# Squares of the powers summed by an accumulating transfer inside SBUF, with all four instruction orders of the first stage rewritten

**Trace summary.** The page is one execution under the profiler, slowest core; times in us unless marked ns, Lnnn a source line. Parts: engine busy times, 40 slices in busy tenths (PEclk is TensorE's granted clock), DMA queues, the critical chain, the costliest instruction groups (busy, mean ns, idle before and its releaser), DMA issues.

```text
span 1118.6 us, 15456 instructions
## 1 busy us (share of the span) xinstructions
PE 1012.4 (91%) x5972; PEld 912.3 (82%) x5972; DVE 680.3 (61%) x1291; ACT 516.7 (46%) x831; POOL 41.5 (4%) x41
## 2 busy tenths in 40 slices
PE   0067599999999999999999999999999999999997
PEld 0066498999899998999999988888888888888886
DVE  5989989999899989994333653423324224233221
ACT  5524476585757566564445753323233223232211
POOL 0000000000000000000000116000000000000000
PEclk9998699999999999999999999999999999999999
DMA  4574562717555364544212522010010100000000
GB/s 170 151 214 135 169 192 80 238 44 216 145 151 174 116 189 122 149 126 125 88 43 71 163 92 72 1 57 1 1 57 0 42 14 0 29 1 1 29 1 30
...
## 3 DMA queue, kind: packets, MB, share of 16 engines
...
## 4 chain that ended last, share of the span: by engine, by line
PE 58%; DVE 3%; ACT 2%; DMA 2%; issue 1%; POOL 0%; ACTq 0%; DVEq 0%
PE s_val L1481 13%; PE s_gate L1481 13%; PE s_acc L1462 13%; PE f_acc L454 7%; PE f_up L445 7%; PE f_turn L995 1%; DMA f_up_stage<-w_val 1%; DMA f_big<-aP 1%; PE f_turn L1026 1%; PE f_turn L1013 1%; PE f_turn L1009 1%; PE s_sum L1403 0%; DMA f_wrk<-f_wrk 0%; ACT f_ramp L680 0%; PE f_turn L979 0%
## 5 line engine op out<-in xcount | busy, mean ns | idle before, releaser
L1433 DVE TENSOR_TENSOR s_silu<-s_silu,s_val 128x512 f32<-128x512 f32 x72 | 49.4, 686 | 234.2 <-PE s_val L1481 234.2
L445 PE MATMUL f_up<-f_x_hi,f_wi_hi 128*128 128x384 f32 x384 | 131.5, 342 | 18.6 <-DVE f_x_lo L905 18.6
L454 PE MATMUL f_acc<-f_g_hi,f_wo_hi 128*128 128x384 f32 x384 | 135.6, 353 | 9.2 <-DVE f_g_lo L915 9.1
L445 PE MATMUL f_up<-f_x_hi,f_wi_lo 128*128 128x384 f32 x384 | 129.3, 337 | 0.0
L445 PE MATMUL f_up<-f_x_lo,f_wi_hi 128*128 128x384 f32 x384 | 129.2, 336 | 0.0
L454 PE MATMUL f_acc<-f_g_hi,f_wo_lo 128*128 128x384 f32 x384 | 129.1, 336 | 0.0
L454 PE MATMUL f_acc<-f_g_lo,f_wo_hi 128*128 128x384 f32 x384 | 128.9, 336 | 0.0
L680 ACT ACTIVATE f_ramp<-f_up,f_consts 128x384 f32<-128x384 f32 x128 | 73.6, 575 | 99.0 <-PE f_up L445 95.3
L1411 ACT ACTIVATE s_g_hi<-s_silu 128x512 fp32r<-128x512 f32 x72 | 45.5, 632 | 158.9 <-DVE s_silu L1433 158.9
L910 DVE SCALAR_TENSOR_TENSOR f_ramp<-f_ramp,f_up 128x384 f32<-128x384 f32 x128 | 70.0, 548 | 66.1 <-ACT f_ramp L683 66.0
L1409 ACT ACTIVATE s_silu<-s_gate 128x512 f32<-128x512 f32 x72 | 43.0, 597 | 131.5 <-PE s_gate L1481 131.4
...
## 6 DMA issues: line engine op xcount, KB each, us to landing
...
```

What stands on the lines that cost most here:

```text
L445: last = nc.tensor.matmul(dst, w[:, i, k, :], xs[:, k, :], start=(k == 0 and w is wi[0] and xs is x[0]), stop=(k == KT - 1 and w is wi[1]))
L454: last = nc.tensor.matmul(acc[k][:, :], w[:, i, k * P:(k + 1) * P], g[:, t % LAG, :], start=(i == 0 and w is wo[0] and g is g_hi), stop=(i ...
L1433: nc.vector.tensor_tensor(silu[:, i % LAG, :], silu[:, i % LAG, :], ps_val[i % 2][:, :], ALU.mult)\
```

**Starting point.**

| | before |
|---|---|
| median of 3 runs | 1121.36 us (1120.89 to 1123.05) |
| the profiled execution, its own time | 1120.52 us |
| its span in the trace | 1118.6 us |
| PE / DVE / ACT / POOL busy | 1012.4 / 680.3 / 516.7 / 41.5 us |
| PE busy in 100:120, 120:140, 140:160 us | 4.54, 14.90, 20.00 us |
| DVE busy in the same | 19.48, 19.03, 18.53 us |
| PE busy in 420:440, 480:500, 500:520 us | 17.75, 19.99, 20.00 us |
| DVE busy in the same | 19.80, 19.02, 12.68 us |
| last key product of VectorE ("k", 2, 7) begins at | 514.6 us |
| one "up" (9 matmuls), one "down" (9 matmuls), in the chain of waits | 1.56, 1.56 us |
| accumulating transfer wrk onto wrk, 576 KB, issue to landing | 5.8 us median |

**Task.**

```python
mag = np.sqrt(a_re * a_re + a_im * a_im)
scale = np.minimum(mag, 0.999) / (mag + 1e-06)
a_re_n, a_im_n = (a_re * scale, a_im * scale)
for t in range(S):
    ar, ai = (a_re_n[:, :, t, :, None], a_im_n[:, :, t, :, None])
    new_re = ar * S_re - ai * S_im
    new_im = ar * S_im + ai * S_re
    kv = np.einsum('bhd,bhe->bhde', k[:, :, t], v[:, :, t])
    S_re, S_im = (new_re + kv, new_im)
    y[:, :, t] = np.einsum('bhd,bhde->bhe', q[:, :, t], S_re)
...
h = x @ w_in                                   # d_ff 2048
g = np.where(h >= 1, h, np.where(h <= -1, 0.0, (h + 1) ** 2 / 4))
y1 = g @ w_out
...
xn = y1 / rms * rms_g
out = (silu(xn @ w_gate) * (xn @ w_val)) @ w_out2   # d_ff 1536
```

**Change tried.** For steps 1 to 7 the sum of the two squares of the powers is made by a DMA that GpSimd issues (source added onto the destination, both in SBUF) in place of VectorE's addition; step 0 keeps VectorE's. All lists (SP_ORDER, PE_ORDER, DVE_ORDER, ACT_ORDER) are rewritten from about the end of the first step on. In numbers of "g" tiles that stand ahead in VectorE's list: ("k", 2, 7) has 89 before and 91 after, ("xlo", 2, 7) has 109 and 100, ("xlo", 2, 1) has 15 in both. In TensorE's list the attention of step 1 begins behind 3 "up" before and 6 after, that of step 7 behind 96 and 91.

```diff
@@ SP_ORDER
-    ("y", 0, 0), ("kT", 2, 0), ("v", 0, 1), ("y", 1, 0), ("v", 1, 1), ("q", 1, 1), ("store_q", 0, 1), ("qT", 0,
-    1), ("y", 2, 0), ("store_q", 1, 1), ("q", 2, 1), ("store_q", 2, 1), ("q", 0, 2), ("store_k", 0, 1), ("w", 11,
...
+    0), ("v", 0, 1), ("y", 1, 0), ("v", 1, 1), ("y", 2, 0), ("q", 1, 1), ("store_q", 0, 1), ("qT", 0, 1), ("w",
...
@@ PE_ORDER
-    ("y", 2, 0), ("st", 2, 0), ("warm", 10, 0), "up", "up", "up", ("kt", 0, 1), ("a", 0, 0, 1), "d0", ("a", 0, 1,
-    1), "d12", "up", ("y", 0, 1), ("st", 0, 1), "d0", "d12", "up", ("kt", 1, 1), "d0", "d12", "up", "d0", "d12",
...
+    ("y", 2, 0), ("st", 2, 0), ("warm", 10, 0), "up", "up", "up", "d0", "d12", "up", "d0", "d12", "up", "d0",
+    "d12", "up", "d0", "d12", ("kt", 0, 1), "up", ("a", 0, 0, 1), ("a", 0, 1, 1), "d0", "d12", "up", ("y", 0, 1),
...
@@ DVE_ORDER
-    2, 1, 0), ("level", 4, 1), ("apply", 0, 1), ("q", 0, 1), ("apply", 1, 1), ("apply", 2, 1), ("q", 1, 1),
-    ("xlo", 1, 0), ("power", 0, 3, 1), ("state", 2, 0), ("scale", 0, 0, 3, 2), ("scale", 1, 0, 3, 2), ("invert",
-    0, 0, 3, 1), ("invert", 1, 0, 3, 1), ("q", 2, 1), ("kk", 0, 3, 1), ("k", 0, 1), ("xlo", 2, 0), ("scale", 2, 0,
-    3, 2), ("w_lo", 8, 9, 0), ("normalise", 0, 3, 2), ("w_lo", 9, 10, 0), ("k", 1, 1), ("w_lo", 10, 11, 0),
...
+    ("level", 4, 1), ("apply", 0, 1), ("q", 0, 1), ("apply", 1, 1), ("apply", 2, 1), ("power", 0, 3, 2), ("xlo",
+    2, 0), ("state", 2, 0), ("w_lo", 7, 8, 0), ("q", 1, 1), ("w_lo", 8, 9, 0), ("scale", 0, 0, 3, 2), ("w_lo", 9,
+    10, 0), ("scale", 1, 0, 3, 2), "g", ("scale", 2, 0, 3, 2), "lo", ("normalise", 0, 3, 2), ("w_lo", 10, 11, 0),
+    ("power", 0, 3, 1), "g", ("invert", 0, 0, 3, 1), ("w_lo", 11, 12, 0), ("invert", 1, 0, 3, 1), "lo", ("w_lo",
+    12, 13, 0), ("kk", 0, 3, 1), ("w_lo", 13, 14, 0), ("k", 0, 1), ("q", 2, 1), ("w_lo", 14, 15, 0), ("block", 1,
...
@@ ACT_ORDER
-    0), ("squares", 0, 3, 2), ("xhi", 0, 0), ("kt", 2, 0), ("xhi", 1, 0), ("y", 2, 0), ("root", 0, 3, 2), ("set",
-    0), ("inverse", 0, 3, 2), ("pow", 0, 2, 1), ("pow", 2, 3, 1), ("pow_inverse", 0, 3, 1), ("xhi", 2, 0), "up",
...
+    ("squares", 0, 3, 2), ("kt", 2, 0), ("xhi", 1, 0), ("y", 2, 0), ("root", 0, 3, 2), ("set", 0), ("pow", 0, 2,
+    1), ("xhi", 2, 0), ("inverse", 0, 3, 2), ("pow", 2, 3, 1), "up", "up", "up", "hi", ("w_hi", 10, 11, 0),
+    ("pow_inverse", 0, 3, 1), ("w_hi", 11, 12, 0), "up", "hi", ("w_hi", 12, 13, 0), ("w_hi", 13, 14, 0), ("nim",
...
@@ -492,7 +493,7 @@
         squared, summed, rooted, logged, inversed = [sem(n) for n in ("squared", "summed", "rooted", "logged", "inversed")]
         scaled, normalised, nim_done = [[sem(f"scaled{m}") for m in range(3)], sem("normalised"), sem("nim_done")]
         scan_link = sem("scan_link")
-        dma_summed = sem("dma_summed")
+        dma_summed, p_dma_summed = sem("dma_summed"), sem("p_dma_summed")
         p_squared, p_summed, p_logged, p_exped = [sem(n) for n in ("p_squared", "p_summed", "p_logged", "p_exped")]
         p_halfway, p_inversed, kk_done, safe_done = [sem(n) for n in ("p_halfway", "p_inversed", "kk_done", "safe_done")]
         q_done, k_done = sem("q_done"), sem("k_done")
@@ -642,7 +643,10 @@
 
         def act_power_inverse(act, h, first, end):
             lanes = chunk_lanes(y1_flat, first, end)
-            act.wait_ge(p_summed, NCH * h + end)
+            if h == 0:
+                act.wait_ge(p_summed, end)
+            else:
+                act.wait_ge(p_dma_summed, 16 * h)
             nc.scalar.activation(lanes, chunk_lanes(big[:, NIM, :], first, end), ACT.Ln).then_inc(p_logged, end - first)
             act.wait_ge(p_logged, NCH * h + end)
             nc.scalar.activation(lanes, lanes, ACT.Exp, scale=-1.0).then_inc(p_exped, end - first)
@@ -734,6 +738,10 @@
             pool.wait_ge(squared, NG * (h + 1))
             pool.dma_start(wrk[:, 0, :], wrk[:, 1, :], accum_op=ALU.add).then_inc(dma_summed, 16)
 
+        def pool_sum_powers(pool, h):
+            pool.wait_ge(p_squared, 2 * NCH * (h + 1))
+            pool.dma_start(big[:, NIM, :], y1_flat, accum_op=ALU.add).then_inc(p_dma_summed, 16)
+
         def dve_mul_add(dve, at, m, factor, three, out):
 
             view = prd[:, 0:4 * m].rearrange("p (f c a) -> p f c a", f=2, c=2)
@@ -831,13 +839,15 @@
             nc.vector.tensor_tensor(rows, rows, wide(wrk[:, 0, cols], 1, 2), ALU.mult).then_inc(normalised, end - first)
 
         def dve_power(dve, h, first, end):
-            dve.wait_ge(p_squared, 2 * (NCH * h + end))
-            lanes = chunk_lanes(big[:, NIM, :], first, end)
-            nc.vector.tensor_tensor(lanes, lanes, chunk_lanes(y1_flat, first, end), ALU.add)\
-              .then_inc(p_summed, end - first)
+
+            if h == 0:
+                dve.wait_ge(p_squared, 2 * end)
+                lanes = chunk_lanes(big[:, NIM, :], first, end)
+                nc.vector.tensor_tensor(lanes, lanes, chunk_lanes(y1_flat, first, end), ALU.add)\
+                  .then_inc(p_summed, end - first)
             if h % 2 == 1 and end == NCH:
                 last = big[:, NIM, SLOT - LANES + NB - 1::NB]
-                dve.wait_ge(p_summed, NCH * (h + 1))
+                dve.wait_ge(p_dma_summed, 16 * h)
                 for i, (op, bound) in enumerate(((ALU.is_ge, SAFE_POWER), (ALU.is_le, 2.0))):
                     wait(dve, safe_done, 2 * (h // 2) + i)
                     nc.vector.scalar_tensor_tensor(out=safe[:, 0:KT], in0=last, scalar=bound, in1=safe[:, 0:KT],
@@ -1112,8 +1122,11 @@
                                     pattern=[[-1, BLK], [-BLK, CB]], channel_multiplier=1).then_inc(masks_done, 1)
             nc.gpsimd.affine_select(out=order, in_=order, compare_op=ALU.is_ge, fill=0.0, base=0,
                                     pattern=[[1, BLK], [BLK, CB]], channel_multiplier=-1).then_inc(masks_done, 1)
-            for h in range(1, STEPS):
-                pool_sum_squares(pool, h)
+            for h in range(1, STEPS + 1):
+                if h < STEPS:
+                    pool_sum_squares(pool, h)
+                if h > 1:
+                    pool_sum_powers(pool, h - 1)
             second["gpsimd"](pool)
 
```

More of the change, by code:

```diff
@@ L206 @@
     1), ("w", 0, 1, 0), ("w", 1, 2, 0), ("w", 2, 3, 0), ("w", 3, 4, 0), ("w", 4, 5, 0), ("w", 5, 6, 0), ("w", 6,
[8 rows of a table removed]
-    ("store_k", 0, 2), ("kT", 0, 2), ("store_q", 1, 2), ("q", 2, 2), ("store_k", 1, 2), ("store_q", 2, 2), ("q",
[16 rows of a table removed]
[23 rows of a table added]
+    ("y", 2, 6), ("store_q", 2, 7), ("store_k", 0, 7), ("kT", 0, 7), ("store_k", 1, 7), ("store_k", 2, 7), ("kT",
+    1, 7), ("qT", 1, 7), ("v", 2, 7), ("y", 0, 7), ("kT", 2, 7), ("qT", 2, 7), ("y", 1, 7), ("y", 2, 7),
 ]
@@ L282 @@
     3, 0), ("block", 10, 0), ("w_lo", 3, 4, 0), ("block", 11, 0), ("block", 12, 0), ("block", 13, 0), ("block",
-    14, 0), ("block", 15, 0), ("totals", 0), ("level", 0, 0), ("level", 1, 0), ("w_lo", 4, 5, 0), ("level", 2, 0),
-    ("w_lo", 5, 6, 0), ("level", 3, 0), ("w_lo", 6, 7, 0), ("level", 4, 0), ("apply", 0, 0), ("q", 0, 0),
-    ("apply", 1, 0), ("power", 0, 1, 0), ("apply", 2, 0), ("power", 1, 2, 0), ("invert", 0, 0, 1, 0), ("q", 1, 0),
-    ("power", 2, 3, 0), ("invert", 1, 0, 1, 0), ("invert", 0, 1, 2, 0), ("kk", 0, 1, 0), ("invert", 1, 1, 2, 0),
@@ L287 @@
-    ("k", 0, 0), ("invert", 0, 2, 3, 0), ("kk", 1, 2, 0), ("invert", 1, 2, 3, 0), ("kk", 2, 3, 0), ("scale", 0, 0,
-    3, 1), ("q", 2, 0), ("scale", 1, 0, 3, 1), ("k", 1, 0), ("scale", 2, 0, 3, 1), ("normalise", 0, 3, 1),
-    ("w_lo", 7, 8, 0), ("mask", 0, 0, 0), ("carry", 1), ("mask", 0, 1, 0), ("block", 1, 1), ("block", 2, 1), ("k",
-    2, 0), ("block", 3, 1), ("state", 0, 0), ("block", 4, 1), ("block", 5, 1), ("block", 6, 1), ("block", 7, 1),
-    ("mask", 1, 0, 0), ("block", 8, 1), ("mask", 1, 1, 0), ("block", 9, 1), ("block", 10, 1), ("block", 11, 1),
@@ L292 @@
-    ("block", 12, 1), ("block", 13, 1), ("state", 1, 0), ("block", 14, 1), ("block", 15, 1), ("totals", 1),
-    ("level", 0, 1), ("xlo", 0, 0), ("level", 1, 1), ("level", 2, 1), ("mask", 2, 0, 0), ("level", 3, 1), ("mask",
-    2, 1, 0), ("level", 4, 1), ("apply", 0, 1), ("q", 0, 1), ("apply", 1, 1), ("apply", 2, 1), ("q", 1, 1),
-    ("xlo", 1, 0), ("power", 0, 3, 1), ("state", 2, 0), ("scale", 0, 0, 3, 2), ("scale", 1, 0, 3, 2), ("invert",
-    0, 0, 3, 1), ("invert", 1, 0, 3, 1), ("q", 2, 1), ("kk", 0, 3, 1), ("k", 0, 1), ("xlo", 2, 0), ("scale", 2, 0,
@@ L297 @@
-    3, 2), ("w_lo", 8, 9, 0), ("normalise", 0, 3, 2), ("w_lo", 9, 10, 0), ("k", 1, 1), ("w_lo", 10, 11, 0),
-    ("block", 1, 2), "g", ("w_lo", 11, 12, 0), ("block", 2, 2), "lo", ("block", 3, 2), "g", ("block", 4, 2),
-    ("w_lo", 12, 13, 0), ("mask", 0, 0, 1), ("mask", 0, 1, 1), ("block", 5, 2), ("k", 2, 1), ("w_lo", 13, 14, 0),
-    "lo", "g", "g", ("w_lo", 14, 15, 0), ("block", 6, 2), ("state", 0, 1), ("block", 7, 2), "lo", ("w_lo", 15, 16,
```

(114 more changed lines are left out.)

**After the run.** About level: a run takes 0.38% less time than it did.

With the change the kernel takes 1117.65 us (median of 8 runs, 1115.64 to 1119.15), against 1120.96 us before (8 runs, 1120.35 to 1123.05): the ratio is 0.9962, with a 95% interval of 0.9949 to 0.9975. It is faster by 0.38% by this ratio, 3.3 us between the medians, and not by the 13 us of the forecast. 1117.65 us also lies outside the forecast's range of 1101 to 1116 us.

A forecast was written before the change was run, and what follows sets the result against it. VectorE, almost always busy to about 515 us, and TensorE's late first "up" were taken to bound the first stage. The start's 11 to 13 us and VectorE's 13.4 us gave 13 us: 1108 us, range 1101 to 1116 us.

The forecast's parts named there:

- the earlier start of TensorE: First stage's start: first "up" at 109 to 112 us instead of 122.62, 11 to 13 us sooner at most, reaching the end.
- VectorE's relief: First stage: seven additions, 9.4 us, leave VectorE; two added tiles cost 2.2 us; last key product moves from 514.6 to 507.4 us.
- The two estimates: Start's gain, 11 to 13 us, and VectorE's sum at its last key product, 7.2 + 6.2 = 13.4 us, said to agree.
- The rival that the forecast named: ScalarE at "pow_inverse" waits for the transfer, 3 us a step over seven steps, ending at 1128 us; slower given 0.10.
- mostly hidden: Transfer of 5.8 us against the addition's 1.35, covered by about two tile pairs, some 6 us, between ScalarE's "pow" and "pow_inverse".

**Why the prediction was wrong.**

The direction was right, and the forecast of 1108 us was four times too large in the gain: 13 us against 3.3 us.

**The main cause: the earlier start of TensorE did not turn into work done.** The forecast took it that the first "up" would come 11 to 13 us sooner, and that this whole advance was TensorE's gain and reached the end. The date was even too careful: the first "up" came 17.3 us sooner (105.33 us against 122.62 us). Counting it as gain is the step that failed. Priced at full clock, the matmuls that TensorE had started by 140 us were only 4.6 us of work ahead of the kernel before, and by 635 us 3.5 us. From 105.33 to 140 us TensorE did 15.5 us of work, waited 11.0 us in three stretches for g_lo (the low part of a tile, which VectorE makes and the matmuls "down" need) and ran 48 of its 89 matmuls at half clock (0.32 us from start to start in place of 0.17 us), an estimate of 7.0 us lost. Before, from its later start to 140 us, it waited 2.3 us and started with 11 matmuls at half clock. VectorE, which makes g_lo, was busy 33.60 us of 35 in 105:140 before. The new list puts splits of weights and tile pieces ahead of the chain of step 1, so the first key product of step 1 came at 125.88 us, not at 120.98 us, and step 1's attention began on TensorE at 140.17 us, not at 129.34 us. With VectorE and ScalarE told to serve the first tiles earlier, the wait for g_lo fell to 3.8 us, TensorE stood 7.0 us for the transposed keys of step 1 instead, and the work ahead at 185 us hardly moved (4.0 against 4.2 us); that kernel took 1114.38 us, ratio 0.9945 (0.9924 to 0.9965), no shown gain over the change. A start date of one engine was taken for progress of the whole.

That 3.5 us of work ahead and 3.3 us between the medians lie so close is luck and confirms nothing. The two profiled runs end 1.0 us apart: the one after lost most of its lead behind 635 us, in a wait of 1.8 us for the second stage's squares (0.5 us before) and a stretch at half clock (granted 0.58 in 653:657, 1.00 before).

**VectorE's relief was counted on top of an idle time that did not stay.** The forecast took 9.4 us off VectorE, added two tiles, and put its last key product at 507.4 us. It began at 522.0 us, 7.4 us later than before:

```profile
L890 DVE TENSOR_TENSOR f_kpk<-f_big,f_kk x12: 551/552/555, 448.8 to 522.0; 128x384 f32<-128x384 f32 x12
```

The windows view of 100:520, before and then after, shows why:

```profile
100.00:520.00 420.00, 387.82 (x2787) 374.62 (x2784) 391.37 (x823) 265.68 (x442) 4.30 (x5) 0.98 0.51 150
```
```profile
100.00:520.00 420.00, 392.90 (x2789) 378.56 (x2790) 378.43 (x806) 261.72 (x440) 10.34 (x12) 0.97 0.58 162
```

VectorE's idle time went from 28.6 to 41.6 us, 12.9 us more than before, while 9.4 us of its work were gone. The first key products of steps 2 to 6 begin at 188.2, 251.6, 316.0, 378.8 and 448.8 us, against 189.0, 252.6, 316.0, 378.4 and 447.8 us before: its chain gained nothing in any of them. The longest of its waits, before and then after:

```profile
DVE f_ramp L910 <- ACT f_ramp L683: 13.6, 12, 2.8
DVE f_g_lo L915 <- ACT f_g_hi L687: 5.4, 4, 2.6
```
```profile
DVE f_g_lo L925 <- ACT f_g_hi L691: 12.5, 11, 2.3
DVE f_ramp L920 <- ACT f_ramp L687: 9.6, 11, 1.5
DVE f_x_lo L915 <- ACT f_x_hi L679: 5.0, 2, 4.5
DVE f_qpk L881 <- DMA f_qraw<-qP: 3.0, 1, 3.0
```

The wait for ScalarE's "hi" (g_lo) grew by 7.1 us, that for its first pass on the tile (ramp) fell by 4.0 us, and the last two were not among the waits before. TensorE in turn had little left to win there: its waits in the first stage between 142 and 640 us went from 11.6 to 10.5 us of 498, 3.8 us less for g_lo and 2.7 us more elsewhere.

**The two estimates were one guess.** 13 us from the start and 13.4 us from VectorE seemed to confirm each other. The first ignored what a started tile needs of VectorE, the second took VectorE's idle time as fixed. Their agreement carried no weight: at 500 us, near the place where the second sum was taken, TensorE was 3.9 us of work ahead and not 13.4.

**What the parts are worth.** The rival that the forecast named, ScalarE standing at the inverse of the powers ("pow_inverse") for the transfer in most steps, 3 us each, did not come in after: 6.5 us in all, in four waits, with the transfer at 6.0 us from issue to landing (5.8 us had been assumed), so "mostly hidden" was right. It is the fate of the transfer in the old lists: there ScalarE waited 27.2 us, in all seven steps, and the kernel took 1137.87 us (ratio 1.0173, 1.0139 to 1.0208). The new lists with VectorE's additions left in, at places chosen by hand, took 1124.54 us (ratio 1.0050, 1.0023 to 1.0078), slower than before as well. As tried, only together do they gain (0.9962, 0.9949 to 0.9975). On the new lists the transfer is worth 0.88%, 9.9 us (by the two intervals 5.4 to 14.5 us when both ends are taken against each other), so the 9.4 us of additions were not shown to be too high a value for the transfer; they were paid out against lists that cost 0.5% with the additions in, where the forecast had given them a gain. Other places for the additions may cost less, and would then make the transfer worth less and the lists cost less. The new lists up to the end of step 1, with the old ones behind, took 1121.08 us, where the kernel before took 1121.92 us beside them (ratio 1.0002, 0.9981 to 1.0022); the other way round it was 1121.48 us (0.9993, 0.9972 to 1.0013). So neither half gains by itself as far as can be seen; in the first, VectorE came to the inverse of step 2 no earlier than before (183.76 against 182.99 us), though TensorE was ahead.

**Open.** Whether a better order at the start gains more was not shown (0.9945, 0.9924 to 0.9965, against 0.9962, 0.9949 to 0.9975). What the half clock costs by itself was not isolated, as the filling matmuls meant to hold the clock were too long and pushed the work back, the first "up" to 112.83 us. How the 12.7 us lost by 140 us divide is therefore read from one trace each: 8.7 us more of waits, and most of the rest half clock.
